# Reads, exponentials, a scatter and output buffers moved in the expert stage of a three-stage kernel

## The diff under test

SyncE issues the tile of expert 2 before any unit read of the loop. For each e it then issues the unit 2e+3, the tile e+3 and the unit 2e+4, each still after the wait for its own buffer. ScalarE takes the exponentials of expert e+1 behind the first ReLU of expert e. GpSimd starts the scatter of the token numbers only when `down` of the expert before the last is done. Each idle tile is copied by both ScalarE (two thirds) and VectorE (one third), where before the two took alternate tiles. The last stage has four output buffers instead of two.

```diff
 # SyncE
+            def x_ahead(r, P, e):
+                if e > (E - 1 if isinstance(r, int) else IDLE):
+                    return
...
+                if e >= 2:
+                    sp.wait_ge(P["gB_done"], P.n(E, e - 1))
...
+                load_x(sp, P[f"xt_in{e % 2}"], e, at)
+            def unit_ahead(P, u):
+                if u < UNITS:
+                    unit_free(sp, P, u - 3)
+                    load_unit(sp, u, w_here[u % 3] if isinstance(P.r, int) else P[f"w{u % 3}"])
...
-                for e in range(E + 1):
...
-                        if e >= 2:
-                            sp.wait_ge(P["gB_done"], e - 1)
-                            at = (e + 1) * REGION
-                            load_x(sp, P[f"xt_in{e % 2}"], e, slice(at, at + TILE))
...
-                    for u in (2 * e + 1, 2 * e + 2):
-                        if 3 <= u < UNITS:
-                            unit_free(sp, P, u - 3)
-                            load_unit(sp, u, w_here[u % 3] if mine else P[f"w{u % 3}"])
...
+                x_ahead(r, P, 2)
+                for e in range(E):
+                    unit_ahead(P, 2 * e + 3)
+                    x_ahead(r, P, e + 3)
+                    unit_ahead(P, 2 * e + 4)
 # GpSimd
             pool.wait_ge(s["find_step"], 4)
+            pool.wait_ge(last["down_done"], NK * (E - 1))
             for n in range(routing.NT):
                 pool.indirect_dma_start(ids_dram, ...)
 # TensorE, idle tiles
-                if k == 0:
-                    pe.wait_ge(last["gB_out"], 1)
-                elif k == 1:
-                    pe.wait_ge(after["table_done"], 1)
-                elif k % 2 == 0:
-                    pe.wait_ge(last["idle_act"], k // 2)
-                else:
-                    pe.wait_ge(s["idle_dve"], k // 2)
+                if k >= 2:
+                    pe.wait_ge(last["idle_act"], k - 1)
+                    pe.wait_ge(s["idle_dve"], k - 1)
 # ScalarE
-                act.activation(kept[:, :, bass.ds(at, TILE)], pX[:, 0:NK, 0:TILE], ACT.Copy).then_inc(P["idle_act"], 1)
+                act.activation(kept[:, 0:2, bass.ds(at, TILE)], (pX, pY)[k % 2][:, 0:2, 0:TILE], ACT.Copy)\
+                    .then_inc(P["idle_act"], 1)
...
-                    if e + 1 < E:
-                        soft(P, e + 1)
                     for i in range(NP):
                         relu(P, e, i)
+                        if i == 0 and e + 1 < E:
+                            soft(P, e + 1)
 # VectorE
-                dve.tensor_copy(kept[:, :, bass.ds(at, TILE)], pY[:, :, 0:TILE]).then_inc(s["idle_dve"], 1)
+                dve.tensor_copy(kept[:, 2, bass.ds(at, TILE)], (pX, pY)[k % 2][:, 2, 0:TILE]).then_inc(s["idle_dve"], 1)
 # last stage
-        o = sb("o", [128, 2, DM])
+        o = sb("o", [128, TB, DM])
...
-                    if n >= 2:
-                        dve.wait_ge(s[f"stored{n % 2}"], 16 * (n // 2))
-                    dve.tensor_copy(o[:, n % 2, :], pO[t][:, 0:DM]).then_inc(s["o_out"], 1)
+                    if b > 0:
+                        dve.wait_ge(s[f"stored{t}"], 16 * b)
+                    dve.tensor_copy(o[:, t, :], pO[t][:, 0:DM]).then_inc(s["o_out"], 1)
```

More of the change, by code:

```diff
@@ L209, in tabulate @@
         link(dve.tensor_tensor(kept, bass.AP(cnt0.tensor, cnt0.offset, [cnt0.ap[0], [0, K]]), few, ALU.is_gt))
[L210 to L215, removed]
+        link(dve.scalar_tensor_tensor(ahead, few, PAD, kept, ALU.subtract, ALU.mult))
+        link(dve.tensor_scalar(table[0:1, SETTLED_AT:SETTLED_AT + K], ahead, PAD, None, ALU.add))
         dve.tensor_tensor(valid, over_r(self.cnt[0:1, :]), thr, ALU.is_gt)
         link(dve.tensor_tensor(t, over_r(self.start[0:1, :]), thr, ALU.add))
-        link(dve.scalar_tensor_tensor(t, t, PAD + TILE, valid, ALU.subtract, ALU.mult))
-        dve.tensor_scalar(table[0:1, COLS_AT:COLS_AT + N], flat(t), PAD + TILE, None, ALU.add)
+        link(dve.scalar_tensor_tensor(t, t, PAD, valid, ALU.subtract, ALU.mult))
+        dve.tensor_scalar(table[0:1, COLS_AT:COLS_AT + N], flat(t), PAD, None, ALU.add)
         link(dve.tensor_reduce(more, valid[:, 1:, :], AX.X, ALU.max))
@@ L1222, in passes, with idle_column @@
                         settle()
+        def idle_column(k):
+            return slice(SETTLED_AT + k, SETTLED_AT + k + 1) if k < FIRST_IDLE - 1 else slice(COLS_AT, COLS_AT + 1)
         def column(eng, i):
-            return eng.value_load(table[0:1, i], min_val=0, max_val=routing.PAD + TILE)
+            return eng.value_load(table[0:1, i], min_val=0, max_val=routing.PAD)
         def unit_here(eng, P, u):
@@ L1239, in sync @@
         def sync(sp):
+            def x_ahead(r, P, e):
+                if e > (E - 1 if isinstance(r, int) else IDLE):
+                    return
+                if isinstance(r, int):
+                    at = slice((e + 1) * REGION, (e + 1) * REGION + TILE)
+                else:
+                    at = bass.ds(sp.value_load(table[0:1, bass.ds(r * routing.R + (ROWS_AT + (e + 1 if e < E else 0)), 1)],
+                                               min_val=0, max_val=routing.R * REGION - TILE), TILE)
+                if e >= 2:
+                    sp.wait_ge(P["gB_done"], P.n(E, e - 1))
+                elif e == 0:
+                    sp.wait_ge(s["again"], r * 80 + (TAILS - 80))
+                load_x(sp, P[f"xt_in{e % 2}"], e, at)
@@ L1247, in body @@
-                for e in range(E + 1):
[L1248 to L1251, removed]
-                        if e >= 2:
-                            sp.wait_ge(P["gB_done"], e - 1)
-                            at = (e + 1) * REGION
-                            load_x(sp, P[f"xt_in{e % 2}"], e, slice(at, at + TILE))
-                    else:
[L1257 to L1262, removed]
-                    for u in (2 * e + 1, 2 * e + 2):
-                        if 3 <= u < UNITS:
-                            unit_free(sp, P, u - 3)
-                            load_unit(sp, u, w_here[u % 3] if mine else P[f"w{u % 3}"])
+                    x_ahead(r, P, 0)
@@ L1268, in sync @@
+                    x_ahead(r, P, 1)
+                x_ahead(r, P, 2)
[3 more added lines that the diff above has]
+                    unit_ahead(P, 2 * e + 4)
             sp.wait_ge(after["sent"], 16 * routing.NT)
@@ L1389, in body @@
                             turn_idle(k)
-                        pe.wait_ge(P["idle_act"], FIRST_IDLE // 2)
-                        pe.wait_ge(s["idle_dve"], FIRST_IDLE // 2)
+                        pe.wait_ge(P["idle_act"], FIRST_IDLE)
+                        pe.wait_ge(s["idle_dve"], FIRST_IDLE)
                     if e + 1 < E:
@@ L1415, in relu, with keep_idle @@
                     .then_inc(P["h_out"], 1)
-            def keep_idle(P, k, i):
+            def keep_idle(P, k):
+                at = column(act, idle_column(k))
                 act.wait_ge(s["idle_turned"], k + 1)
-                at = column(act, i)
-                act.activation(kept[:, :, bass.ds(at, TILE)], pX[:, 0:NK, 0:TILE], ACT.Copy).then_inc(P["idle_act"], 1)
+                if k > 0:
+                    act.wait_ge(P["idle_act"], k)
+                act.activation(kept[:, 0:2, bass.ds(at, TILE)], (pX, pY)[k % 2][:, 0:2, 0:TILE], ACT.Copy)\
+                    .then_inc(P["idle_act"], 1)
             def body(r, P):
@@ L1424, in body @@
                 for e in range(E):
-                    if e + 1 < E:
-                        soft(P, e + 1)
                     for i in range(NP):
                         relu(P, e, i)
+                        if i == 0 and e + 1 < E:
+                            soft(P, e + 1)
                     if isinstance(P.r, int) and e == 0:
-                        for k in range(0, FIRST_IDLE, 2):
-                            keep_idle(P, k, slice(SETTLED_AT + k, SETTLED_AT + k + 1))
+                        for k in range(FIRST_IDLE):
+                            keep_idle(P, k)
             passes(act, body, lambda: act.activation(scr[:, 0:1], ident[:, 0:1], ACT.Copy))
@@ L1467, in keep_idle @@
             def keep_idle(k):
-                at = column(dve, slice(SETTLED_AT + k, SETTLED_AT + k + 1) if k < FIRST_IDLE - 1
-                            else slice(COLS_AT, COLS_AT + 1))
+                at = column(dve, idle_column(k))
                 dve.wait_ge(s["idle_turned"], k + 1)
-                dve.tensor_copy(kept[:, :, bass.ds(at, TILE)], pY[:, :, 0:TILE]).then_inc(s["idle_dve"], 1)
+                if k > 0:
+                    dve.wait_ge(s["idle_dve"], k)
+                dve.tensor_copy(kept[:, 2, bass.ds(at, TILE)], (pX, pY)[k % 2][:, 2, 0:TILE]).then_inc(s["idle_dve"], 1)
             def body(r, P):
@@ L1481, in body @@
                                  wide[:, NW:NW + routing.NT])
-                    for k in range(1, FIRST_IDLE, 2):
+                    for k in range(FIRST_IDLE):
                         keep_idle(k)
-                    dve.wait_ge(P["idle_act"], FIRST_IDLE // 2)
```

(12 more changed lines are left out.)

## What the kernel has to compute

```python
out = x.copy()
do_compute = x @ w_skip > 0
xc = x[do_compute]
logits = xc @ w_gate
e_idx = np.argmax(logits, axis=1)
probs = softmax(logits);  gate_w = probs[arange, e_idx]
for e in range(8):                      # w1[e]: 384x1024, w2[e]: 1024x384
    mask = e_idx == e
    h = np.maximum(xc[mask] @ w1[e], 0.0)
    y[mask] = gate_w[mask, None] * (h @ w2[e])
out[do_compute] = xc + y
# last stage: w_in 384x2048, w_out 2048x384
h = out @ w_in
g = h * (1.0 / (1.0 + np.exp(-h)))
return g @ w_out
```

## Where the time went without the edit

| | |
|---|---|
| Time, median of 3 | 968.2 us (960.73 to 973.33) |
| Profiled execution, its own time | 970.72 us |
| Its span in the trace | 969.0 us |
| TensorE matmul busy | 853.3 us, 88% |
| VectorE / ScalarE / GpSimd busy | 356.2 / 335.0 / 172.7 us |
| Granted TensorE clock, mean | 0.949 |
| DMA queue q1 (tile and unit reads among others) | 60.48 MB |

### One profiled run, no edit

One profiled execution on the slowest core, in us unless ns is written; L12 is line 12 of the kernel. 1 busy time (PEld: TensorE's weight loads), 2 busy tenths in 40 slices (PEclk: granted clock), 3 DMA queues, 4 the chain that ended last, 5 costly groups with the idle time before them and its releaser, 6 DMA issues.

```text
span 969.0 us, 12770 instructions
## 1 busy us (share of the span) xinstructions
PE 853.3 (88%) x5092; PEld 784.9 (81%) x5092; DVE 356.2 (37%) x667; ACT 335.0 (35%) x560; POOL 172.7 (18%) x218
## 2 busy tenths in 40 slices
PE   1599999999996678887736999999999999999994
PEld 0388899889996678877736999999999999899993
DVE  1688868778564212222202212212212212222111
ACT  6878868876521100000000122222222221322220
POOL 2210113124023233333560000100100100001001
PEclk9799999999998799888877999999999999999997
DMA  9999639833522745445593000000000000000000
GB/s 175 168 246 173 88 38 156 141 54 74 155 91 78 209 160 171 145 161 191 108 125 73 1 1 1 33 1 1 33 1 1 34 1 9 25 1 32 1 1 33
DMA packets 168182, 77.28 MB, mean 80 GB/s; under 512 B 145608, under 2 KB 161320, under 8 KB 168112
## 3 DMA queue, kind: packets, MB, share of 16 engines
q1 hardware_dynamic: 162352, 60.48, 31.2%
q0 software_dynamic: 5760, 15.86, 4.9%
HBM read 60.77 MB, written 15.56 MB: 79 GB/s over the span
## 4 chain that ended last, share of the span: by engine, by line
PE 82%; DMA 9%; ACT 3%; DVE 2%; issue 2%; SPq 0%; POOL 0%; ACTq 0%; DVEq 0%; POOLq 0%
PE f_pO L1610 21%; PE f_pU L1600 20%; DMA xt<-xs 8%; PE e_pY L1362 8%; PE e_pH L1348 6%; PE sc L519 4%; PE yp L550 4%; PE yp L549 3%; PE kvp L533 3%; PE tq L503 2%; PE tk L508 2%; PE cs L478 2%; PE cs L112 2%; PE cs L491 1%; PE cs L492 1%
## 5 line engine op out<-in xcount | busy, mean ns | idle before, releaser
L1610 PE MATMUL f_pO<-wo,gT 128*128 128x384 f32 x1152 | 216.3, 337 | 0.0
L1600 PE MATMUL f_pU<-f_xT,wi 128*128 128x512 f32 x864 | 212.6, 392 | 0.8 <-DVE f_xT L1548 0.8
L1610 PEld LDWEIGHTS f_pO<-wo,gT 128*128 128x128 f32 x1152 | 205.0, 187 | 6.9
L1600 PEld LDWEIGHTS f_pU<-f_xT,wi 128*128 128x128 f32 x864 | 160.9, 188 | 30.6 <-DVE f_xT L1548 1.3
L1564 DVE TENSOR_TENSOR gT<-g,gT 128x512 fp32r<-128x512 f32 x96 | 66.4, 691 | 269.8 <-ACT gT L1588 269.8
L1583 ACT ACTIVATE g<-f_pU 128x512 f32<-128x512 f32 x96 | 57.4, 598 | 300.1 <-PE f_pU L1600 300.1
L1348 PE MATMUL e_pH<-e_xT,ring 128*128 128x224 f32 x384 | 89.8, 399 | 49.6 <-ACT hT L1414 49.6
L1348 PEld LDWEIGHTS e_pH<-e_xT,ring 128*128 128x128 f32 x384 | 83.7, 221 | 54.3 <-ACT hT L1414 51.7
L1554 POOL DMA_INDIRECT out<-o,ids_in x24 | 23.5, 980 | 418.8 <-DVE o L1572 415.2
L1362 PE MATMUL e_pY<-hT,ring 128*128 128x224 f32 x384 | 75.0, 356 | 0.0
L1362 PEld LDWEIGHTS e_pY<-hT,ring 128*128 128x128 f32 x384 | 73.0, 192 | 0.2
(11 more groups left out here) (183 smaller groups left out, 1027.3 us busy)
## 6 DMA issues: line engine op xcount, KB each, us to landing
ring<-in_moe_w SPq DMA_DIRECT2D x16, 1536.0 KB, 8.1
ring<-in_a_re SPq DMA_DIRECT2D x8, 576.0 KB, 7.6
ring<-in_a_im SPq DMA_DIRECT2D x8, 576.0 KB, 8.6
ring<-in_q SPq DMA_DIRECT2D x8, 576.0 KB, 8.4
ring<-in_k SPq DMA_DIRECT2D x8, 576.0 KB, 8.2
vraw<-in_v SPq DMA_DIRECT2D x8, 576.0 KB, 4.7
xs<-zero SPq DMA_DIRECT2D x9, 343.0 KB, 6.2
part<-in_moe_w_in POOLq DMA_DIRECT2D x12, 256.0 KB, 4.0
```

The costliest lines, as they stand in the source:

```text
L1600: mm = pe.matmul(pU[f % 2][:, :], wi[:, pw, c, f * 128:(f + 1) * 128], xT[b % 2][:, px, c, :], start=(k == 1), stop=(k == NK * len(TERMS)))
L1610: mm = pe.matmul(pO[t][:, 0:DM], gT[f % GB][:, pg, t * 128:(t + 1) * 128], wo[:, pw, f, :], start=(f == 0 and k == 0), stop=(f == NF - 1 a ...
```

## Expected

The prediction took TensorE as the expert stage's working engine, stopped by late tile reads. From 968 us it took 49.6 (stops), 13 (clock) and 1.5 (tail) and added 4 (GpSimd's pieces): 908 us, range 898 to 923.

## Timing with the edit

New time over old: 0.9299, so faster.

The changed kernel takes 901.68 us (median of 10, 899.5 to 902.69). The kernel before takes 969.21 us over its 10 runs (960.73 to 973.33). The ratio is 0.9299, with a 95% interval of 0.9273 to 0.9325: about 67.5 us less.

A forecast was written before the change was run, and what follows sets the result against it.

The forecast's parts named there:

- GpSimd's pieces: The 20 pieces the last stage needs: denser unit reads make them ready at 485 to 500 us, costing about 4 us.
- the idle tiles: Idle tiles copied in split form by two engines: changes about nothing.
- The stops: TensorE's waits after half the up product in experts 1 to 6: all 49.6 us should go.
- The exponentials: On ScalarE, in front of the ReLUs and waiting for the tile read; moving them helps remove the 49.6 us.
- The scatter of token numbers: Beside it expert 6's tile read takes 28 us; moving it behind the last read helps remove the 49.6 us.
- The clock behind the stops: 24 matmuls after each stop took 6.3 to 7.5 us against 4.6; some 13 us come back.
- The tail: End of the kernel, after the last matmul: four output buffers save about 1.5 us.

## Review

### Why the prediction was right

It forecast 908 us with 898 to 923, and 901.7 us was measured. Direction and mechanism held, and the gain was 67.5 us against the 60 forecast. One term was wrong, 4 us for GpSimd's pieces that did not come; without it the sum would have been 904 us. Another, the idle tiles, was put at nothing and gave 1.7 us.

**The main cause.** In the kernel before, SyncE issued the tile read of the next expert behind a unit read that had to wait for the down product. ScalarE's ReLUs, standing behind the exponentials of that tile, therefore held TensorE for 4.5 to 5.8 us in five experts and for 24.4 us in the sixth. With the new order of reads alone the kernel took 907.47 us against 968.57. With the tile read moved by a single place, ahead of the unit that waits for down, it took 903.46 against 969.82. Both traces show 0.0 us of idle time before the up matmuls, where the kernel before shows 49.6.

**The stops, forecast at 49.6 us: right.** The changed kernel's trace has none of them. The prediction called the reads 8 to 9 us late; that is about how long they took from issue to landing (median 8.1 us), and TensorE stood for less, because it still had half an up product of 4.7 us to do after the issue.

**The exponentials, named as part of the chain: right, but they are not the cause.** Moved alone they left all six stops and shortened them by 13.9 us in sum (49.6 to 35.7); the kernel took 954.99 us. Once the reads come early their place gives nothing that the traces show: with the new order alone the idle time is 0.0 as well.

**The scatter of token numbers: right as a cost before, wrong as a part of the gain of this change.** Held back alone it brought 18.5 us (950.12 against 968.57): the sixth stop fell from 24.4 to 5.7 us and the slowest tile read fell from 27.8 to 9.0 us. But the prediction counted on the move, and the move is not needed with the new order. With the wait taken out of the changed kernel the time stayed at 900.74 us, since the last piece ends at about 473 us and by then the weights are read. The scatter starts at about the same time in all of these (473.05 us before, 473.60 changed, 472.01 without the wait); what changed is where the experts are at that time. So the parts don't add: alone they gave 61.1, 13.6 and 18.5 us, 93 in sum, out of the same 64 us of stops and slow clock. Whoever tests such parts one by one has to know that.

**The clock behind the stops, forecast at 13 us: right.** Up matmuls were busy for 89.8 us before and 76.4 after, which is 13.4 us. In the six experts with a stop it is 14.3 us; in expert 0, ahead of the first stop, the up product took 0.9 us more than before (11.67 against 10.81). The down matmuls, busy for 75.0 and 74.1 us, differ by the one down product of expert 0, which also comes before any stop, so this 0.9 us is not credited to the change. Behind three of the stops the granted clock was 0.72 to 0.75 on the mean of the next 6.3 to 6.6 us and behind the other three 0.63 to 0.64 over 7.3 to 7.4 us, against 1.00 in the changed kernel. The Trainium skill, "TensorE: Matmul & The Clock Gate", section "HAM oscillation — how this bites in real kernels", tells of the same pattern: waits for DMA between groups of matmuls, so that every group begins at the low clock. The trace agrees for these six stops. So a stop here costs its length and, behind it, another 1.7 to 2.9 us (24 matmuls in 6.3 to 7.5 us instead of 4.6). That part did not grow with the length: behind the stop of 24.4 us it was 1.7.

**GpSimd's pieces, forecast to cost 4 us: the step that failed.** The prediction took it that unit reads 9 instead of 13 us apart (9.6 in the trace) would slow the pieces and have them ready at 485 to 500 us. They were ready at 473.4 us, against 472.9 before, and the last stage started at 484.1 with over 10 us to spare. GpSimd's waits for pieces came to 95.2 us in sum (51.7 and 43.5) against 93.5 (49.1 and 44.4). The following are the changed kernel's waits of GpSimd (what it waited for: us in total, times, longest):

```profile
POOL wi L1306 <- DMA part<-in_moe_w_in: 51.7, 12, 7.2
POOL wo L1306 <- DMA part<-in_moe_w_out: 43.5, 8, 7.6
```

The prediction read three single waits (2.7, 5.8 and 7.7 us) and scaled them by how often units come. These are waits of GpSimd and not the time of a read, and the sum over all 20 moved by 1.7 us only. From issue to landing a piece took 5.1 us in the median, against 5.3 before. In the five other kernels the waits came to 89.5 to 97.3 us, with early and with late reads. The traces don't show why the sum is so steady.

**The idle tiles, forecast at nothing: 1.7 us, and 0.7 more in the turn behind them.** These rows show the first and the last idle tile and the turn of the next expert, changed kernel first, kernel before second.

```profile
333.18 0.74 PE L1375 MATMUL e_pX<-ident,idle 112*128 112x112 f32 x6
...
338.79 0.76 PE L1375 MATMUL e_pY<-ident,idle 112*128 112x112 f32 x6
340.77 0.77 PE L1330 MATMUL e_pX<-ident,xt 112*128 112x112 f32 x6 [1.22 <-ACT store L1419]
```

```profile
334.04 0.74 PE L1378 MATMUL e_pX<-ident,idle 112*128 112x112 f32 x6
...
341.53 0.74 PE L1378 MATMUL e_pY<-ident,idle 112*128 112x112 f32 x6
343.37 1.15 PE L1328 MATMUL e_pX<-ident,xt 112*128 112x112 f32 x6 [1.10 <-ACT store L1420]
```

From the first idle tile to the turn it is 7.59 us instead of 9.33. The turn and the gate behind it start the down product after 1.05 us instead of 1.79. Only the 1.7 us can be put down to the new copies: with the new order alone, and so with the old copies, the stretch stayed at 9.31 us, but the turn behind it was short as well. The 0.7 us are the clock: in the kernel before it was 0.56 on the mean of the turn and the gate (343.4 to 345.2 us), and with the new order alone 1.00.

**The tail, forecast at 1.5 us: right.** From the last matmul's end to the end of the span it is 12.5 us (899.5 - 887.03) instead of 14.0 (969.0 - 955.03). With the new order alone, and so with two output buffers, it was 14.0 as well. The four copies now run back to back and none waits for an output buffer, where before the third waited 2.95 us. The first row is of the kernel before, the others are of the changed one:

```profile
957.54 0.56 DVE L1572 COPY o<-f_pO 128x384 f32<-128x384 f32 x1 [2.95 <-DMA out<-o,ids_in]
...
885.51 2.12 DVE L1574 COPY o<-f_pO 128x384 f32<-128x384 f32 x4 [2.89 <-PE f_pO L1612]
...
890.72 0.98 POOL L1556 DMA_INDIRECT out<-o,ids_in  x1 [0.30 <-issue]
```

The two profiled executions differ by 69.5 us: 49.6 from the stops, 14.3 from the matmuls behind them, 1.7 from the idle tiles, 1.5 from the tail, and 2.0 because the expert stage began earlier in this one execution (318.7 against 320.7 us). That start lay between 318.0 and 319.5 us in the other kernels too, whatever their expert stage was, so it is not credited to the change. What is left, 0.4 us, is small sums of both signs, among them those of expert 0: an up product longer by 0.9 us, and a turn, gate and down product shorter by 1.6.

### What to carry to other kernels

When one engine issues several streams of reads in order, each read inherits the waits of all that stand ahead of it; list the reads by when their buffers come free and compare with when they are needed. A small read (here 343 KB) belongs in front of the big one that waits longest, and one place was enough: 903 us against 970. Change the order first, then test what the other parts still bring, because parts that attack the same stop don't add.

### What the runs showed of the hardware

The size of the scatter's effect was not expected. The 24 indirect transfers of token numbers (128 numbers of 4 bytes each) moved next to nothing, and yet unit reads of 1.5 MB under way with them took 24 and 27 us instead of about 8. The DMA view of the kernel before, 489 to 504 us (40 slices of busy share and GB/s, then each queue's packets, MB and share):

```profile
DMA  5899999779999899947869912958893149899989
GB/s 139 229 287 304 361 412 344 268 272 225 187 238 208 124 99 55 55 55 66 37 67 33 66 22 44 85 19 55 99 87 33 11 66 175 274 285 317 197 66 120
...
q1 hardware_dynamic: 1025, 2.26, 99.8%
q0 software_dynamic: 329, 0.01, 3.1%
```

In nearly half of the stretch (slices 15 to 33) the queue moves 11 to 99 GB/s, although the engines are shown as busy for about six tenths of that time; in the slices before, they moved up to 412 GB/s. The scatter itself suffers too: a median of 14.2 us to land here, 7.5 us in the changed kernel, where no read runs beside it. The Trainium skill, "DMA: Bandwidth & Descriptors", section "Queues, rings and completion order", says that each DMA engine takes the queues in turn, a packet at a time. The trace shows both streams slower together, which fits, but not that the turns are the cause; why packets this small cost the other queue so much is not shown by any run here.

A stop of TensorE need not be long to bring the clock down. With the exponentials moved alone, four stops of 2.71 to 2.77 us were followed by 12 matmuls in 4.22 us (granted clock 0.59 on the mean behind each), while after one of 2.62 us the same 12 took 2.54 us at a granted clock of 1.00. Whether the 0.1 us of length or something else decided, no run here shows.
